# Attention probabilities scaled before they are turned, and value products that give columns of x

**Trace summary.** One profiled execution on the slowest core, in us unless ns is written; L12 is line 12 of the kernel. 1 busy time (PEld: TensorE's weight loads), 2 busy tenths in 40 slices (PEclk: granted clock), 3 DMA queues, 4 the chain that ended last, 5 costly groups with the idle time before them and its releaser, 6 DMA issues.

```text
span 628.7 us, 10327 instructions
## 1 busy us (share of the span) xinstructions
PE 622.0 (99%) x3085; PEld 521.2 (83%) x3085; DVE 307.7 (49%) x747; ACT 311.1 (49%) x564; POOL 306.5 (49%) x251
## 2 busy tenths in 40 slices
PE   8999999999999999999999999999999999999997
PEld 6888888888888888877888888888888888888886
DVE  8768766655877666553333342233433322333333
ACT  5665555554655555553444454444544444544443
POOL 7236555554565555634444444444444444444442
PEclk9999999999999999999999999999999999999999
DMA  7878443222222221012332300000010000100001
GB/s 179 217 239 256 139 135 101 76 75 80 73 68 69 67 67 43 1 34 102 100 100 100 102 4 1 0 0 0 4 65 1 0 0 0 67 0 0 0 0 67
DMA packets 20035, 41.38 MB, mean 66 GB/s; under 512 B 3040, under 2 KB 9312, under 8 KB 20000
## 3 DMA queue, kind: packets, MB, share of 16 engines
q1 hardware_dynamic: 19424, 40.75, 21.9%
q10 hardware_dynamic: 576, 0.20, 0.2%
HBM read 37.80 MB, written 3.15 MB: 65 GB/s over the span
## 4 chain that ended last, share of the span: by engine, by line
PE 96%; DVE 2%; issue 1%; ACT 0%; POOL 0%; DVEq 0%; ACTq 0%; POOLq 0%
PE ps_y L549 14%; PE ps_h L516 14%; PE ps_y L541 14%; PE ps_y L543 14%; PE ps_h L521 14%; PE ps_h L526 14%; PE ps_b L490 4%; PE ps_b L474 2%; PE ps_y L490 1%; PE ps_s L465 1%; PE ps_s L463 1%; PE ps_h L501 1%; PE ps_s L449 1%; DVE work L910 1%; PE ps_y L556 1%
## 5 line engine op out<-in xcount | busy, mean ns | idle before, releaser
L1224 POOL TENSOR_TENSOR wout_lo<-w_raw,wout_hi 128x512 fp32r<-128x512 f32 x96 | 124.9, 1301 | 190.6 <-ACT wout_hi L827 190.6
L1129 DVE TENSOR_SCALAR g_hi<-square,gate 128x512 fp32r<-128x512 f32 x96 | 68.9, 718 | 281.1 <-ACT square L861 281.1
L541 PE MATMUL ps_y<-g_hi,wout_hi 128*128 128x512 f32 x384 | 150.2, 391 | 0.0
L543 PE MATMUL ps_y<-g_hi,wout_lo 128*128 128x512 f32 x384 | 149.6, 390 | 0.0
L1218 POOL TENSOR_TENSOR win_lo<-w_raw,win_hi 128x512 fp32r<-128x512 f32 x96 | 125.2, 1304 | 18.2 <-ACT win_hi L741 13.5
L855 ACT ACTIVATE relu<-ps_h 128x512 f32<-128x512 f32 x96 | 57.5, 599 | 117.7 <-PE ps_h L526 116.6
L827 ACT CAST wout_hi<-w_raw 128x512 fp32r (+1 forms) x96 | 59.7, 621 | 109.4 <-PE ps_y L549 106.5
L549 PE MATMUL ps_y<-g_lo,wout_hi 128*128 128x512 f32 x384 | 106.4, 398 | 0.9 <-DVE g_lo L1136 0.9
L516 PE MATMUL ps_h<-x_hi,win_hi 128*128 128x512 f32 (+1 forms) x380 | 104.9, 398 | 0.0
L521 PE MATMUL ps_h<-x_lo,win_hi 128*128 128x512 f32 (+1 forms) x380 | 102.0, 390 | 0.0
L526 PE MATMUL ps_h<-x_hi,win_lo 128*128 128x512 f32 (+1 forms) x380 | 101.9, 390 | 0.0
(11 more groups left out here) (107 smaller groups left out, 483.3 us busy)
## 6 DMA issues: line engine op xcount, KB each, us to landing
w_raw<-w_in SPq DMA_DIRECT2D x32, 512.0 KB, 3.6
qk_raw<-qk_in SPq DMA_DIRECT2D x67, 192.0 KB, 3.3
values<-v_in SPq DMA_DIRECT2D x40, 132.0 KB, 2.1
out<-tables SPq DMA_DIRECT2D x8, 256.0 KB, 2.6
out<-work SPq DMA_DIRECT2D x4, 256.0 KB, 2.1
w_raw<-qk_in SPq DMA_DIRECT2D x4, 192.0 KB, 4.6
qk_raw<-qk_in SPq DMA_DIRECT2D x4, 128.0 KB, 3.6
w_raw<-qk_in SPq DMA_DIRECT2D x4, 128.0 KB, 3.1
```

The costliest lines, as they stand in the source:

```text
L541: nc.tensor.matmul(ps_y[:, k, 0:n], wout_hi[:, j % 2, k * P:(k + 1) * P], g, start=bank_read is not None, stop=False)
L543: nc.tensor.matmul(ps_y[:, k, 0:n], wout_lo[:, j % 2, k * P:(k + 1) * P], g, start=False, stop=False)
L1129: nc.vector.tensor_scalar(g_hi[:, j % 2, 0:size], squares, s_gate, b_gate, ALU.mult, ALU.add).then_inc(g_hi_done, 1)
L1224: nc.gpsimd.tensor_tensor(wout_lo[:, j % 2], raw[:, CT:], wout_hi[:, j % 2], ALU.subtract).then_inc(wout_lo_done, 1)
```

**Old kernel.**

| what | value |
|---|---|
| time, median of 3 runs | 630.53 us (630.5 to 630.53) |
| the profiled execution: its time | 630.53 us |
| the profiled execution: its span | 628.7 us |
| granted TensorE clock | 0.999 of full |
| TensorE (PE) busy | 622.0 us (99%) |
| VectorE (DVE) busy | 307.7 us (49%) |
| ScalarE (ACT) busy | 311.1 us (49%) |
| GpSimd (POOL) busy | 306.5 us (49%) |
| TensorE's waits from 60 to 290 us, in all | 0.9 us |
| one record of an fp32 128x256 product (L449) | 379 ns |
| g_f (L1133), mean from 320 to 600 us, where no attention runs | 542 ns |
| one pair's score products (L463, L465): first start, last end | 174.58 us, 175.21 us |
| start of that pair's turn (L474) | 180.53 us |

**Task.**

```python
scores = (q @ k.T) / sqrt(64) - slope[h] * dist        # 2 batches, 8 heads, 768 positions
scores = where(is_global | is_local, scores, -1e9)     # first 8 keys, or the last 96
a = exp(scores - max(scores)); a = a / (sum(a) + 1e-9)
x = (a @ v)                                            # heads side by side: 1536 x 512
h = x @ w_in;  g = s * relu(h)**2 + b;  x = g @ w_out  # layer 0: 512 -> 2048 -> 512
h = x @ w_in2; g = relu(h)**2;        out = g @ w_out2 # layer 1
```

**Patch.** The row sums are now taken by the exponentials themselves (an accumulated output of ScalarE). VectorE adds 1e-9, inverts, and multiplies the probabilities of both heads, 128x256 each, in place; TensorE turns them only then. The value products have the values as the stationary side (128 columns, both heads) and the turned probabilities of both heads as the moving side (256 columns), so that two products give x with its features on the partitions; of the four quarters of the result, the two that belong to one head each are used. ScalarE and VectorE split these 64x128 quarters into x_hi and x_lo pair by pair, and no rows are turned. The lead's 16 pairs (n = 0 to 15) keep the old way; the seventeenth (n = 16), which is turned in the lead, is done in the new way. The ones that gave the row sums move to the outer columns of the values.

```diff
+            def transpose_scaled(n, j, bank):
+                pe.wait_ge(probs_scaled, 2 * scaled(n) + 2)
+                for seg in range(2):
+                    for h in range(2):
+                        c = 2 * seg + h
+                        last = nc.tensor.transpose(bank[:, c * P:(c + 1) * P],
+                                                   probs[:, j % 2, h * WIN + seg * P:h * WIN + (seg + 1) * P], ident[:])
+                last.then_inc(pt_ready, 1)
+            def weigh_scaled(n, j, bank, v):
+                pe.wait_ge(pt_copied, n + 1)
+                for seg in range(2):
+                    first = 2 * seg * VB + VB - D
+                    last = nc.tensor.matmul(bank[:, 0:2 * P], v[:, first:first + 2 * D],
+                                            probs_t[:, j % 2, 2 * seg * P:(2 * seg + 2) * P],
+                                            start=(seg == 0), stop=(seg == 1))
+                last.then_inc(pv_ready, 1)
...
                 if pending:
                     if isinstance(n, int) and n - 1 == LED:
-                        led_value_products(LED, ps_b)
+                        pe.wait_ge(led_v_loaded[place(LED)], 16 * (LED // PLACES + 1))
+                        weigh_scaled(LED, before_j, ps_b, led_values(LED))
                     else:
                         pe.wait_ge(v_loaded[before_j], 16 * (tile - LEAD + (1 if j > 1 else 0)))
-                        value_products(n - 1, before_j, ps_b, values[:, before_j])
+                        weigh_scaled(n - 1, before_j, ps_b, values[:, before_j])
                 def turn():
                     if new:
-                        pe.wait_ge(rows_ready, n)
-                        transpose_probs(n, j, ps_b)
+                        pe.wait_ge(xp_lo_done, 2 * scaled(n))
+                        transpose_scaled(n, j, ps_b)
                     down_hi(s - 1, before_j, CT)
-                    transpose_rows(tile - 1, ps_h[:, 1], s)
                     down_lo(s - 1, before_j, CT, True)
-                    up(u, s, g, j, turn)
+                    up(u, s, g, j, attention, turn)
                 else:
-                    if pending and j == 1:
-                        pe.wait_ge(xt_lo_done, tile)
                     if begun or not attention:
                         up(u, s, g, j)
-                    if pending and j == 0:
-                        transpose_rows(tile - 1, ps_h[:, 1], s)
...
+            def split_pair_hi(n, tile, j, bank):
+                act.wait_ge(pv_ready, n + 1)
+                for h in range(2):
+                    nc.scalar.copy(x_of_head(x_hi, tile, j, h), out_of_head(bank, h)).then_inc(xp_hi_done, 1)
...
-                if boundary:
-                    split_xt_hi(tile - 1, ps_h[:, 1])
+                if pending:
+                    split_pair_hi(n - 1, tile - 1 if j == 0 else tile, (j - 1) % HP, ps_b)
                 if new:
-                    exponentials(n, j)
+                    exponentials(n, j, summed=True)
...
+            def scale_probs(n, j):
+                dve.wait_ge(probs_ready, 2 * n + 2)
+                nc.vector.tensor_scalar(inverse[:], sums[:, j % 2], 1.0e-9, None, ALU.add).then_inc(scale_link, 1)
+                dve.wait_ge(scale_link, 2 * scaled(n) + 1)
+                nc.vector.reciprocal(inverse[:], inverse[:]).then_inc(scale_link, 1)
+                dve.wait_ge(scale_link, 2 * scaled(n) + 2)
+                for h in range(2):
+                    weights = probs[:, j % 2, h * WIN:(h + 1) * WIN]
+                    nc.vector.tensor_scalar(weights, weights, inverse[:, h:h + 1], None, ALU.mult
+                                            ).then_inc(probs_scaled, 1)
+            def split_pair_lo(n, tile, j, bank):
+                for h in range(2):
+                    dve.wait_ge(xp_hi_done, 2 * scaled(n) + h + 1)
+                    nc.vector.tensor_tensor(x_of_head(x_lo, tile, j, h), out_of_head(bank, h),
+                                            x_of_head(x_hi, tile, j, h), ALU.subtract).then_inc(xp_lo_done, 1)
...
-                    normalise(n - 1, HP - 1, tile - 1, ps_b)
                 if new:
                     negated_scores(n, j, ps_s)
-                if pending and not boundary:
-                    normalise(n - 1, (j - 1) % HP, tile - 1 if j == 0 else tile, ps_b)
-                if boundary:
-                    split_xt_lo(tile - 1, ps_h[:, 1])
+                if pending:
+                    split_pair_lo(n - 1, tile - 1 if j == 0 else tile, (j - 1) % HP, ps_b)
                 if new and not is_last_pair(u, g, j):
                     split_next(tile, j)
+                if new:
+                    scale_probs(n, j)
...
+        padded = np.ones(a.shape[:3] + (P, 2 * VB), a.dtype)
+        padded[..., VB - D:VB + D] = a.transpose(0, 1, 2, 4, 3, 5).reshape(a.shape[:3] + (P, 2 * D))
+        return padded.reshape(-1, P, 2 * VB)
```

More of the change, by code:

```diff
@@ L93, in block_mixed_stack @@
         nmax = sb("nmax", [P, 2, 2])
+        sums = sb("sums", [P, 2, 2])
+        inverse = sb("inverse", [P, 2])
         rowsum = sb("rowsum", [P, 1])
@@ L188, in block_mixed_stack @@
         rows_ready = sem("rows_ready")
+        scale_link = sem("scale_link")
+        probs_scaled = sem("probs_scaled")
+        xp_hi_done = sem("xp_hi_done")
+        xp_lo_done = sem("xp_lo_done")
         xt_ready = sem("xt_ready")
@@ L275, in split, with scaled, x_of_head, out_of_head @@
             return n - LED
+        def scaled(n):
+            return n - LED
+        def x_of_head(x, tile, j, h):
+            return xt_part(x, tile)[h * D:(h + 1) * D, j]
+        def out_of_head(bank, h):
+            return bank[h * D:(h + 1) * D, h * P:(h + 1) * P]
         PLACES = 2 * HP
@@ L405, in head @@
                                  ).then_inc(all_loaded, 16)
-                    v_own = v_in[:, :, h * VB:h * VB + D].rearrange(
+                    v_own = v_in[:, :, VB - D + h * D:VB + h * D].rearrange(
                         "(i b p) r d -> b p r i d", b=B, p=HP)
@@ L493, in value_products, with transpose_rows @@
                 last.then_inc(pv_ready, 1)
-            def transpose_rows(tile, bank, relus=0):
-                wait(pe, relu_done, relus)
+            def transpose_rows(tile, bank):
                 pe.wait_ge(rows_ready, HP * tile + HP)
@@ L502, in transpose_rows, with up @@
                 last.then_inc(xt_ready, 1)
-            def up(u, s, g, j, between=lambda: None):
+            def up(u, s, g, j, attention=0, between=lambda: None):
                 tokens = tokens_of(u)
                 wait(pe, relu_done, s - 1)
-                if is_first(g) and j == 0 and layer_of(u) == 0:
-                    pe.wait_ge(xt_hi_done, (tokens[0] + tokens[1]) // P)
+                opens = is_first(g) and j == 0 and layer_of(u) == 0
+                if opens:
+                    if attention:
+                        pe.wait_ge(xp_hi_done, 2 * HP * NG * u)
+                    else:
+                        pe.wait_ge(xt_hi_done, (tokens[0] + tokens[1]) // P)
                 pe.wait_ge(win_hi_done, s + 1)
@@ L517, in up @@
                                      start=(k == 0), stop=False)
-                if is_first(g) and j == 0 and layer_of(u) == 0:
-                    pe.wait_ge(xt_lo_done, (tokens[0] + tokens[1]) // P)
+                if opens:
+                    if attention:
+                        pe.wait_ge(xp_lo_done, 2 * HP * NG * u)
+                    else:
+                        pe.wait_ge(xt_lo_done, (tokens[0] + tokens[1]) // P)
                 for k in range(KC):
@@ L576, in turn @@
                     wait(pe, pt_copied, n - 1)
+                    if n == LED:
+                        transpose_scaled(n, n % HP, t_bank[n % 2])
+                        return
                     transpose_probs(n, n % HP, t_bank[n % 2], n < SP_PAIRS)
@@ L755, in split_next_win_hi, with exponentials @@
                 nc.scalar.copy(win_hi[:, k % 2], raw_weights(4 * chunk + k)[:, 0:CT]).then_inc(win_hi_done, 1)
-            def exponentials(n, j, keys=WIN):
+            def exponentials(n, j, keys=WIN, summed=False):
                 for h in range(2):
@@ L764, in exponentials @@
                     nc.scalar.activation(probs[:, j % 2, h * WIN:h * WIN + keys], scores[:, j % 2, h * WIN:h * WIN + keys],
-                                         ACT.Exp, bias=nmax[:, j % 2, h:h + 1], scale=-1.0).then_inc(probs_ready, 1)
+                                         ACT.Exp, bias=nmax[:, j % 2, h:h + 1], scale=-1.0,
+                                         accum_out=sums[:, j % 2, h:h + 1] if summed else None).then_inc(probs_ready, 1)
             def copy_pt(n, j, bank, columns=4 * P):
@@ L792, in lead @@
                         copy_led(n - 2)
-                    exponentials(n, n, P if n < SP_PAIRS else WIN)
+                    exponentials(n, n, P if n < SP_PAIRS else WIN, n == LED)
                     if n == LED - 1:
@@ L842, in step @@
```

(19 more changed lines are left out.)

**After the run.** The kernel now needs 8.5% more time.

The changed kernel took 684.0 us (median of 4 runs, 683.67 to 684.32) against 630.52 us: 1.0848 times as long, 95% interval 1.0829 to 1.0867, or 53.5 us more. Its profiled execution took 684.32 us, with a span of 682.5 us.

A forecast was written before the change was run, and what follows sets the result against it. The prediction took TensorE, 99% busy, to bound the kernel. Stalls of 31 us, less 2 us saved and some 4 us for better overlapping pairs, on top of 630.52 us gave about 655 us, range 629 to 672 us.

The forecast's parts named there:

- the order of the turns: VectorE before the turn: addition and both scalings alternate with GpSimd's k_lo, wout_lo, win_lo, ending about 6.4 us after the scores.
- the rival: VectorE's two-element addition takes no turn with GpSimd; scalings done 4.9 us after scores, nothing stalls, 628.5 us; chance of faster 0.14.
- the wait per step: TensorE, before turning the scaled probabilities, stalls about 1 us in each of 31 pairs behind the lead: 31 us.
- pairs that overlap better: Term taken off TensorE's stalls behind the lead: some 4 us.
- What TensorE saves: Eight row turns gone, about 3 us; value products about 0.85 us for 0.82; TensorE's balance about -2 us.

**Why the prediction was right in its direction and wrong in its size.**

**The main cause.** The changed kernel took 684.0 us for 630.5 because the change puts VectorE's addition and two scalings in front of the turn of the probabilities (their transposes by TensorE), at the moment when GpSimd works through its three subtractions of the step, k_lo, wout_lo and win_lo. VectorE's three read and write SBUF, the on-chip memory, as GpSimd's do. They go by turns with it, so the two scalings take 2.41 us, where ScalarE needs 0.91 us for the same work, and TensorE waited for them 30 times, 48.9 us in all. With the 128x2 addition left out the kernel took 646.1 us; with the scalings moved to ScalarE as well 635.07 us; with GpSimd's wout_lo cut to half its columns, and VectorE untouched, 664.4 us; with no scaling at all 625.6 us.

The Trainium skill, page "SBUF — State Buffer", section "Who interferes with whom", states that `tensor_scalar` is among the VectorE operations that can take the port pair shared with GpSimd, that the pair is held for a whole instruction, and that ScalarE has its own ports. The traces agree: 1.15 us for an addition on 128x2 that ended 0.03 us after k_lo, and 0.91 us for both scalings on ScalarE while k_lo ran.

**The step that held: the order of the turns.** The prediction let the addition and both scalings go by turns with GpSimd: it had the addition behind k_lo, the first scaling behind wout_lo and the second behind win_lo, the last one ending 6.4 us after the scores. The order was so, and the end came 6.7 us after the scores (211.36 to 218.03) in one step and 6.9 us in another of the usual 9.0 us (229.28 to 236.17). That the time came so near is in part luck: k_lo ended 4.0 and 4.2 us after the scores where 3.3 were assumed, and from there to the end it took 2.7 us where 3.1 were assumed. One reason for the late k_lo is a wait that the sum has no term for: VectorE now splits x by pair in front of the casts and stood idle for ScalarE's x_hi, 0.28 us in the one step and 0.49 us in the other. The doubt that the prediction named, that an addition of two elements might take no turn, is settled: it did, and that decided 38 us. But the rival's time, 628.5 us, would not have come either: with the addition left out the scalings ended 5.7 us after the scores (209.27 to 214.93), where the rival had 4.9, and the kernel took 646.1 us.

**The step that failed: the wait per step.** The prediction put TensorE's wait at about 1 us in each of 31 steps and took 4 us off for pairs that overlap better. In 27 of the 30 it was 1.4 to 1.6 us by the profile (1.09 in one, 3.43 and 3.81 in two) and 0.17 us more than that, since idle time is counted from the modelled end of the last product (216.39 and 0.39 us), 0.17 us after the next one could have started (0.22 us after). Part of the difference is the end of the scalings (6.7 to 6.9 us for 6.4), part the turn itself, which starts 0.15 us after them; and TensorE was ready 5.25 us after the scores where 5.35 was assumed. No pair overlapped better: after the turn the chain is closed (down_lo, scores, mask, splits, casts, addition, scalings, turn), so each step pays anew. Over 30 waits that is 48.9 + 30 x 0.17 = 54 us, where the prediction had 31 - 4 = 27 us. Two of the waits, 3.43 and 3.81 us, are more than twice the usual; in those two steps VectorE began the mask 2.6 and 3.0 us after the scores and not 0.1.

**What the prediction left out: the clock.** In the profiled execution TensorE ran at half clock for some microseconds behind each of the two long waits. By the windows of the changed kernel (us; busy time and count of PE, PEld, DVE, ACT, POOL; granted clock; DMA share; GB/s):

```profile
50.60:52.60 2.00, 1.91 (x7) 1.74 (x8) 1.55 (x3) 0.59 (x1) 0.00 (x0) 0.50 1.03 314
...
198.00:202.80 4.80, 4.78 (x16) 4.14 (x17) 2.25 (x7) 1.20 (x2) 0.00 (x0) 0.50 0.02 3
```

0.50 is 1.2 GHz of 2.4. From the turn at 50.69 to the start of the up products at 54.65 it took 3.96 us, where a usual step (209.34 to 211.87) took 2.53; from the turn at 198.02 to the start of the x_lo products at 204.45 it took 6.43 us for 3.64 (209.34 to 212.98). Together 4.2 us.

The other traces agree in part: behind waits of 2.89 and 3.27 us (GpSimd's wout_lo halved) and of 3.64 and 4.03 us (a second addition) the granted clock fell to 0.50 too, and with waits of 2.21 and 2.59 us (no addition) it was 1.00 throughout. But the drops are not in every execution: with wout_lo halved, the four executions took 663.4 us twice at a mean granted clock of 1.000, 665.4 at 0.997 and 666.6 at 0.994; with the addition left out, 644.4 us at 1.000 and 646.1 to 647.2 us at 0.997 to 0.995. So the 4.2 us belong to this execution of the changed kernel (0.992); two others had 0.995 and took about 0.5 us less.

**What TensorE saves.** The prediction said 2 us, from eight row turns of 0.35 us and products that cost about the same. Without any scaling the kernel was 4.9 us faster than before. In the kernel before, a step with row turns took 0.47 us longer than another (7.79 for 7.32), eight times, 3.8 us; and a step without scaling was 0.05 us shorter (29.07 us for four, 7.27 for 7.32), 1.6 us in 31; together 5.4 us by the steps, and 4.9 us in the time. The value products take 0.67 us from start to start (211.20 to 211.87), where they took 0.82 before and 0.85 were assumed, but the up products right behind them take 1.11 us, where they took 1.01.

**The sum.** 54 us of waits, 4.2 us at half clock and 4.9 us saved give 53.3 us; 53.5 were measured in the median, and 53.8 in the profiled execution. Against the forecast of 655 us, the waits are 27 us of what was missing and the clock 4 us, and 3 us more than assumed were saved.

**What to carry to other kernels.**

An instruction's price on VectorE is what it meets there: before work from SBUF to SBUF is put on VectorE in front of something that TensorE waits for, look in the timeline at what GpSimd does at that moment, and count one GpSimd instruction for each addition or scaling of VectorE that works from SBUF to SBUF, small ones too, up to as many as GpSimd has in the step. The reciprocal did not count here. A busy share of 49% on both engines said nothing of this. And where a kernel is one closed chain per step, a delay is paid in every step; a long single wait can be paid a second time in TensorE's clock, as here behind waits of 2.89 to 4.03 us, but not in every execution.

**What the runs showed of the hardware that was not expected.**

- An addition on 128x2 elements took 1.15 us beside a GpSimd subtraction (0.16 us at the least in the same kernel), about as long as a 128x256 scaling (median 1.14 us, 0.35 at the least); a reciprocal on the same 128x2 took 0.17 us beside the same instruction.
- A second such addition behind the first cost 0.24 us a step, not 1.2: GpSimd had only three instructions in a step to wait for.
- In the profiled execution of the changed kernel the granted clock was 0.50 after waits of 3.43 and 3.81 us; from 60 to 186 us and from 210 to 296 us, with a wait of 1.1 to 1.6 us in each step, it was 1.00.
- ScalarE's exponential with an accumulated sum brings a record of its own for the sum, 0.18 to 0.19 us each; ScalarE had the room for it.
